# Linear attention with two expert layers: state products on four array quarters, next pair's first scores moved, the row sums' diagonal behind the forward scan, turned products read from PSUM

## The edit

- **Products read from PSUM.** `k_t` and `r_t` and ScalarE's copies into them are gone. `keys_of` reads banks 0 and 1, `receptance_of` banks 2 and 3, each with one instruction over both banks. The next turn into banks 0 and 1 waits for `key_s` (w) or for ScalarE's take of w (k).
- **One mask instruction** for both heads of a half.
- **`keys_of(n+1)`** stands between `own_of(n+1)` and mask half 1 instead of behind the carry.
- **`own_diagonal(n+1)`** waits for `prefix_of(n+1)`; the first `own_products` waits for `prefix_of(0)`. In the first pair `keys_of(0)` comes ahead of `prefix_of(0)`.
- **Four quarters.** Half 1's output has its heads swapped on the partitions (`y_of`: 64 (i ^ h)), and `mix_state` goes through both halves chunk by chunk, so four neighbouring products have four different quarters of the array. `to_rows` has a second form for the swapped half, `embeddings` makes 16 small products for 8, and the copies that make `to_rows` move from VectorE (`rows_matrix`) to ScalarE's start.
- **Order on TensorE.** `scores(n+1, 0)` follows `mix_state(n)`, and `rows_of(n, 0)` comes behind it.

```diff
...
@@ -232,7 +230,12 @@
     with ctx:
-        bank = [ctx.enter_context(nc.psum_tensor(f"bank{i}", [P, 512], F32)) for i in range(8)]
+        turn_banks = ctx.enter_context(nc.psum_tensor("turn_banks", [P, 2, 512], F32))
+        score_banks = ctx.enter_context(nc.psum_tensor("score_banks", [P, 2, 512], F32))
+        bank = [turn_banks[:, 0], turn_banks[:, 1], score_banks[:, 0], score_banks[:, 1]] + [
+            ctx.enter_context(nc.psum_tensor(f"bank{i}", [P, 512], F32)) for i in range(4, 8)]
 
...
@@ -589,8 +593,9 @@
 
+            pool.wait_ge(prefix_ok, 1)
+            own_products(0)
             pool.wait_ge(suffix_ok, 2)
-            own_products(0)
             own_times_u(0)
@@ -600,6 +605,7 @@
                     own_times_u(n + 2)
+                pool.wait_ge(prefix_ok, n + 2)
                 own_diagonal(n + 1)
@@ -649,22 +655,15 @@
 
-            def take(n, name):
-                if name == "w" and n >= 2:
+            def take(n):
+                if n >= 2:
                     act.wait_ge(prefix_ok, n - 1)
-                if name == "k" and n >= 2:
-                    act.wait_ge(key_ok, n - 1)
-                if name == "r" and n >= 2:
-                    act.wait_ge(rec_ok, n - 1)
                 if n == 0:
                     act.wait_ge(decay_set, 2)
                 for x in range(2):
-                    act.wait_ge(turned, turn_no(n, name, x) + 1)
-                    src = bank[x + (2 if name == "r" else 0)][:, 0:HALF * P].rearrange("q (c t) -> q c t", c=HALF)
-                    half = slice(HALF * x, HALF * (x + 1))
-                    dst = (k_t if name == "k" else r_t)[:, n % 2, half] if name != "w" else \
-                        decay[:, n % 2, 1:].rearrange("q (c t) -> q c t", c=CH)[:, half, 0:P]
-                    act.copy(dst, src).then_inc(taken, 1)
+                    act.wait_ge(turned, turn_no(n, "w", x) + 1)
+                    act.copy(decay[:, n % 2, 1:].rearrange("q (c t) -> q c t", c=CH)[:, HALF * x:HALF * (x + 1), 0:P],
+                             bank[x][:, 0:HALF * P].rearrange("q (c t) -> q c t", c=HALF)).then_inc(taken, 1)
 
@@ -720,22 +719,29 @@
             act.activation(emb_s[:, 2:3], emb_s[:, 1:2], ACT.Sqrt).then_inc(emb_root, 1)
-            take(0, "w")
-            take(0, "k")
+            take(0)
+            act.wait_ge(consts, 1)
+            act.wait_ge(rows_clear, 1)
+            for x in range(2):
+                for i in range(2):
+                    rows = slice(64 * (i ^ x), 64 * (i ^ x) + D)
+                    act.copy(to_rows[rows, x, :, D * i:D * (i + 1)],
+                             ident[rows, rows].unsqueeze(1).broadcast_to([D, PAIRS, D])).then_inc(emb_ready, 1)
+            act.wait_ge(emb_turned, 1)
+            for i in range(2):
+                rows = slice(64 * i, 64 * i + D)
+                act.copy(to_rows[rows, :, :, PW:], bank[7][rows, 0:2 * PAIRS * E].rearrange(
+                    "q (x p e) -> q x p e", x=2, p=PAIRS)).then_inc(emb_ready, 1)
             act.wait_ge(zeroed, 4)
-            take(0, "r")
             total_of(0)
-            take(1, "w")
+            take(1)
             for n in range(ALL):
                 key_rows_of(n)
-                if n + 1 < ALL:
-                    take(n + 1, "k")
                 if n + 2 < ALL:
-                    take(n + 2, "w")
+                    take(n + 2)
                 if n:
                     tokens_of(n - 1, 1)
                 if n + 1 < ALL:
-                    take(n + 1, "r")
                     spread_of(n)
...
@@ -967,22 +961,27 @@
 
+            def turned_half(banks):
+                return banks[:, :, 0:HALF * P].rearrange("q x (c t) -> q x c t", c=HALF)
             def keys_of(n):
                 dve.wait_ge(suffix_ok, n + 1)
-                dve.wait_ge(taken, k_turns(n))
+                dve.wait_ge(turned, k_turns(n))
                 if n >= 2:
                     dve.wait_ge(scored, 2 * (n - 1))
                     dve.wait_ge(rows_turned, n - 1)
-                dve.tensor_tensor(key_s[:, n % 2], k_t[:, n % 2], products[:, n % 2, 0, :, 1:P + 1], ALU.mult
+                dve.tensor_tensor(key_s[:, n % 2].rearrange("q (x c) t -> q x c t", x=2), turned_half(turn_banks),
+                                  products[:, n % 2, 0, :, 1:P + 1].rearrange("q (x c) t -> q x c t", x=2), ALU.mult
                                   ).then_inc(key_ok, 1)
 
             def receptance_of(n):
-                dve.wait_ge(taken, r_turns(n))
+                dve.wait_ge(turned, r_turns(n))
                 dve.wait_ge(prefix_ok, n + 1)
                 if n >= 2:
                     dve.wait_ge(mixed, 2 * (n - 1))
                     dve.wait_ge(scored, 2 * (n - 1))
-                dve.tensor_tensor(rec_s[:, n % 2], r_t[:, n % 2], products[:, n % 2, 1, :, 0:P], ALU.mult
+                dve.tensor_tensor(rec_s[:, n % 2].rearrange("q (x c) t -> q x c t", x=2), turned_half(score_banks),
+                                  products[:, n % 2, 1, :, 0:P].rearrange("q (x c) t -> q x c t", x=2), ALU.mult
                                   ).then_inc(rec_ok, 1)
@@ -997,10 +996,9 @@
                     dve.wait_ge(own_ready, n + 1)
-                for i in range(2):
-                    dve.copy_predicated(score[:, n % 2, HALF * h:HALF * (h + 1), i],
-                                        later[:, :, :].bitcast(I32),
-                                        bank[2 + i][:, 0:HALF * P].rearrange("q (c t) -> q c t", c=HALF)).then_inc(masked, 1)
+                dve.copy_predicated(score[:, n % 2, HALF * h:HALF * (h + 1)].rearrange("q c i t -> q i c t"),
+                                    later[:, :, :].bitcast(I32).unsqueeze(1).broadcast_to([P, 2, HALF, P]),
+                                    turned_half(score_banks)).then_inc(masked, 1)
 
@@ -1052,20 +1050,21 @@
             suffix_of(0)
+            keys_of(0)
             prefix_of(0)
-            keys_of(0)
             receptance_of(0)
             suffix_of(1)
             dve.wait_ge(consts, 4)
             for n in range(ALL):
                 mask(n, 0)
-                if n + 1 < ALL and n:
-                    own_of(n + 1)
                 if n == 0:
                     own_of(0)
+                elif n + 1 < ALL:
+                    own_of(n + 1)
+                if n + 1 < ALL:
+                    keys_of(n + 1)
                 mask(n, 1)
                 if n == 0:
-                    rows_matrix()
                     own_of(1)
@@ -1077,7 +1076,6 @@
                 if n + 1 < ALL:
-                    keys_of(n + 1)
                     receptance_of(n + 1)
...
@@ -1399,11 +1398,12 @@
                     s = turn_no(n, name, x)
-                    if name == "r":
-                        if n and x == 0:
-                            pe.wait_ge(masked, 4 * n)
-                    elif s >= 2:
-                        pe.wait_ge(taken, s - 1)
+                    if name == "r" and n:
+                        pe.wait_ge(masked, 2 * n)
+                    if name == "k":
+                        pe.wait_ge(taken, 2 * n + x + 1)
+                    if name == "w" and n:
+                        pe.wait_ge(key_ok, n)
                     for j in range(HALF):
...
@@ -1444,15 +1444,17 @@
             def y_of(h, i, c):
-                return bank[5 - h][64 * i:64 * (i + 1), c * P:(c + 1) * P]
+                return bank[5 - h][64 * (i ^ h):64 * (i ^ h) + 64, c * P:(c + 1) * P]
 
 
             def mix_values(n, h):
                 s = 2 * n + h
                 if n == 0:
                     pe.wait_ge(zeroed, 4)
-                pe.wait_ge(masked, 2 * s + 2)
+                pe.wait_ge(masked, s + 1)
                 if h:
@@ -1467,27 +1469,29 @@
 
-            def mix_state(n, h):
+            def mix_state(n):
                 pe.wait_ge(state_ready, n + 1)
                 for c in range(HALF):
-                    m = HALF * h + c
-                    for i in range(2):
-                        rows = slice(64 * i, 64 * (i + 1))
-                        if m:
-                            ins = pe.matmul(y_of(h, i, c), state[rows, n % 2, m - 1], rec_s[rows, n % 2, m],
-                                            start=False, stop=(c == HALF - 1))
-                ins.then_inc(mixed, 1)
+                    for h in range(2):
+                        m = HALF * h + c
+                        for i in range(2):
+                            rows = slice(64 * i, 64 * (i + 1))
+                            if m:
+                                ins = pe.matmul(y_of(h, i, c), state[rows, n % 2, m - 1], rec_s[rows, n % 2, m],
+                                                start=False, stop=(c == HALF - 1))
+                        if c == HALF - 1:
+                            ins.then_inc(mixed, 1)
 
             def rows_of(n, h):
                 s, p = 2 * n + h, n % PAIRS
                 if s == 0:
-                    pe.wait_ge(emb_ready, 2)
```

(15 more changed lines are left out.)

41 lines of the change are left out of this document (16 added, 25 removed).

## The computation

```python
def _attn_ref(r, k, v, w, u):            # B, H, S, D = 4, 8, 768, 48
    state = np.zeros((B, H, D, D)); y = np.zeros_like(r)
    for t in range(S):
        kt, vt, rt, wt = (k[:, :, t], v[:, :, t], r[:, :, t], w[:, :, t])
        cur = np.einsum('bhd,bhe->bhde', u[None] * kt, vt)
        y[:, :, t] = np.einsum('bhd,bhde->bhe', rt, state + cur)
        state = wt[:, :, :, None] * state + np.einsum('bhd,bhe->bhde', kt, vt)
    return y
```

## Where the time went without the edit

| | us |
|---|---|
| median of 3 runs | 758.86 (757.75 to 759.08) |
| the profiled execution | 756.63 |
| its span, first to last instruction | 754.9 |
| busy: PE, DVE, ACT, POOL | 704.2, 427.8, 301.8, 128.7 |
| granted TensorE clock, mean | 0.984 |

### Its profile

One profiled execution on the slowest core, in us unless ns is written; L12 is line 12 of the kernel. 1 busy time (PEld: TensorE's weight loads), 2 busy tenths in 40 slices (PEclk: granted clock), 3 DMA queues, 4 the chain that ended last, 5 costly groups with the idle time before them and its releaser, 6 DMA issues.

```text
span 754.9 us, 12856 instructions
## 1 busy us (share of the span) xinstructions
PE 704.2 (93%) x4778; PEld 631.0 (84%) x4778; DVE 427.8 (57%) x647; ACT 301.8 (40%) x642; POOL 128.7 (17%) x120
## 2 busy tenths in 40 slices
PE   6798897888589999999999999999999999999995
PEld 6687786777479999999999998898888988989885
DVE  7899999998676666564544545324324333242231
ACT  4466665665365765553443443202112022021110
POOL 4742443341152220000000000020010100201102
PEclk9999999999699999999999999999999999999999
DMA  8966675561177555434334320010000000100001
GB/s 177 198 146 132 133 153 123 122 176 33 31 214 227 175 175 169 144 87 143 106 86 142 105 63 1 0 43 1 11 33 1 32 10 1 43 0 11 32 0 43
DMA packets 148680, 66.44 MB, mean 88 GB/s; under 512 B 119560, under 2 KB 146320, under 8 KB 148624
## 3 DMA queue, kind: packets, MB, share of 16 engines
q1 hardware_dynamic: 131024, 51.13, 26.9%
q0 software_dynamic: 3072, 9.54, 4.0%
q10 hardware_dynamic: 14528, 5.03, 2.5%
HBM read 56.14 MB, written 9.54 MB: 87 GB/s over the span
## 4 chain that ended last, share of the span: by engine, by line
PE 78%; DVE 10%; issue 8%; POOL 1%; DMA 1%; SPq 1%; ACT 0%; DVEq 0%; POOLq 0%
PE bank L1377 23%; PE bank L1379 23%; PE bank L1378 23%; PE bank L1422 3%; PE bank L1477 2%; DVE score L1001 2%; PE bank L1489 1%; DVE bank L1008 1%; DVE products L954 1%; PE bank L1558 1%; DVE rec_s L985 1%; DVE state L1017 1%; PE bank L1409 1%; PE bank L1432 1%; DMA x_got<-x_tokens,slot_tok 1%
## 5 line engine op out<-in xcount | busy, mean ns | idle before, releaser
L1377 PE MATMUL bank<-bh,mh 128*128 128x512 f32 x324 | 127.4, 393 | 0.0
L1379 PE MATMUL bank<-bh,ml 128*128 128x512 f32 x324 | 126.7, 391 | 0.0
L1378 PE MATMUL bank<-bl,mh 128*128 128x512 f32 x324 | 125.7, 388 | 0.0
L635 POOL DMA_INDIRECT out_dram<-o_put,slot_tok x24 | 25.2, 1051 | 438.8 <-DVE o_put L1347 438.8
L1356 DVE TENSOR_TENSOR g<-bank,g 128x512 f32<-128x512 f32 x36 | 24.9, 692 | 122.6 <-ACT g L882 122.6
L1298 DVE SCALAR_TENSOR_TENSOR hl<-bank,hh 128x432 fp32r<-128x432 f32 x64 | 38.8, 607 | 73.2 <-ACT hh L835 71.8
L1379 PEld LDWEIGHTS bank<-bh,ml 128*128 128x128 f32 x324 | 60.6, 187 | 14.3
L882 ACT COPY g<-bank 128x512 f32<-128x512 f32 x36 | 21.1, 587 | 127.0 <-PE bank L1379 127.0
L1378 PEld LDWEIGHTS bank<-bl,mh 128*128 128x128 f32 x324 | 60.8, 188 | 13.1
L1377 PEld LDWEIGHTS bank<-bh,mh 128*128 128x128 f32 x324 | 60.9, 188 | 12.4
L1377 PE MATMUL bank<-xh,w1h 128*128 128x432 f32 x192 | 70.5, 367 | 0.5 <-DVE xl L1258 0.5
(11 more groups left out here) (200 smaller groups left out, 1385.2 us busy)
## 6 DMA issues: line engine op xcount, KB each, us to landing
w_raw<-in_moe_w_dram SPq DMA_DIRECT2D x77, 384.0 KB, 3.3
raw_w<-in_w_dram SPq DMA_DIRECT2D x32, 144.0 KB, 3.4
raw_r<-in_r_dram SPq DMA_DIRECT2D x32, 144.0 KB, 3.0
vals<-in_v_dram SPq DMA_DIRECT2D x32, 144.0 KB, 3.0
x_tokens<-x_rows ACTq DMA_DIRECT2D x32, 144.0 KB, 2.9
raw_k<-in_k_dram SPq DMA_DIRECT2D x30, 144.0 KB, 3.3
w_raw<-in_moe_w_out_dram SPq DMA_DIRECT2D x3, 384.0 KB, 3.2
w_more<-in_moe_w_dram SPq DMA_DIRECT2D x2, 384.0 KB
```

Source lines behind the costliest of these rows:

```text
L635: pool.indirect_dma_start(out=out, out_offset=bass.IndirectOffsetOnAxis(ap=slot_tok[:, n:n + 1], axis=0), in_=o_put[:, n % SB, :], in_offs ...
L1377: pe.matmul(dst, sh, mh_, start=first, stop=False)
L1378: pe.matmul(dst, sh, ml_, start=False, stop=False)
L1379: return pe.matmul(dst, sl_, mh_, start=False, stop=last)
```

## On the chip

Change in run time: -2.2%.

The changed kernel takes 741.56 us (median; 739.84 to 744.01) against 758.97 (757.75 to 759.35) for the kernel before, a ratio of 0.978, 95% interval 0.9765 to 0.9800. It is 17.4 us faster; 19.9 had been predicted (739.0, range 734 to 748). The profiled execution took 742.08 us (736.7 predicted), its span is 740.3 (735.0), its mean granted clock 0.98.

What follows compares the result with a forecast made beforehand. VectorE, 95% busy, was taken to bound the recurrence. Terms of -16.9 us (13 periods), -2.9 (ahead of pair 1), -0.95 (pair 14) and +1.0 (tail) gave -19.8, taken as 19.9: 739.0 us, range 734 to 748.

Steps and rivals of the forecast that it cites:

- Step 1: GpSimd's select waits for the forward scan, which falls from 2.77 to 1.77 us: -1.00 us per plain pair.
- rival A: The select meets the suffix scan instead and costs up to 1.0 us per pair, 752 us in all; chance 0.08.
- Step 2: keys_of moves into the wait before the second mask: -0.48 us per plain pair, covered by 0.1 to 0.2 us.
- rival B: TensorE feeds tight operand waits late; turn of k 0.5 us late each pair gives 745.5 us; chance 0.14.
- Step 3: One mask of 768 elements for two of 384: 0.98 us, step 0.88, -0.14 us per plain pair for both masks.
- Step 4: key_s and rec_s read PSUM: +0.02 us for both per plain pair, bounds 0 to +0.1 each.
- Step 5: New TensorE waits behind key_s delay the key-value products, so the carry waits: +0.09 us per plain pair.
- Step 6: State products on four quarters: loads between 0.6 and 1.07 us, 0.6 taken; not on the path either way.
- first_of: In pairs 5, 9 and 13, right behind the state, it meets the select: +0.7 us each, 2.1 together.
- Ahead of pair 1: Prologue, with GpSimd's first products started earlier: pair 1's first mask at 29.6 for 32.50 us, -2.9 us.
- rival D: TensorE's granted clock drops to its lower level in every pair, 6 us more each, 816 us; chance 0.03.
- The tail: ScalarE's last spread_of queues behind a later row pass, the last key rows behind it: +1.0 us (0 to 1.5).

Runs made afterwards that it cites:

- experiment 1: Kernel before with only the select's wait for the forward scan: 752.51 us (758.62 beside it); changed kernel without that wait: 753.03 us (742.72 beside it).
- experiment 3: Changed kernel with ScalarE copying the turned r to SBUF again, so rec_s has two SBUF operands: 747.92 us (0.985 to the kernel before).
- after_two_quarters: Changed kernel without the swap of heads in half 1, so all state products use the same two quarters: 745.96 us (0.983 to the kernel before).
- experiment 6: Changed kernel with the row pass of the pair before put ahead of the turn of w on TensorE: 740.08 us (0.976 to the kernel before).
- experiment 2: Changed kernel timed again (742.72 us) and with fillers that move the raw tiles' addresses (740.76, 741.75); kernel before with a 64-byte filler: 764.74 us.
- after_aligned: Changed kernel with a filler of 96 bytes per partition, raw tiles at 0 past 256: 741.75 us.
- after_pad: Changed kernel with a filler of 1664 bytes per partition, raw tiles back at 32 past 256: 740.76 us.
- improved: Changed kernel with 96-byte filler, experiment 6's order, rec_s ahead of batch work, last spread_of behind last key rows, GpSimd's first products a scan earlier: 734.95 us.
- experiment 7: The run of improved, several alterations at once against the changed kernel: 734.95 us (0.970 to the kernel before).

## Looking back

### Why the prediction was right, and where its terms were off

**The bound** was read rightly: VectorE was 95% busy before and is 98% busy now, and what was taken from it came off the period.

**Step 1, the scan.** Right in size (2.77 to 1.77 in each pair) and in its cause (experiment 1). The slack to the suffix scan was put at 0.1 to 0.2 us and is 0.27; rival A didn't come in any of the 13 periods. It did come once ahead of them (below). That `rec_s` would cost nothing beside the select was taken from a rule and not from a row; it came out (0.95 us), and experiment 3 shows that it would have cost 0.44 us per plain pair with the operand in SBUF.

**Step 2, the keys.** Right: no idle time before the second mask or before `key_s`, and the cover that I put at 0.1 to 0.2 us is as thin as that: in `after_two_quarters` it is gone and the period grows at once (rival B's mechanism).

**Step 3, the masks, was mis-sized.** A single mask of 768 elements takes 1.04 us with a step of 0.93 and 0.91, not 0.98 with 0.88. I had worked it out from one instruction of 384 elements and a slope taken from other operations; one for two saves 0.06 us per pair (steps of 0.93 and 0.91 for 0.93 and 0.97), where I had taken 0.14. The two instructions took 1.04 and 1.07 together in the earlier trace rows. This is 0.08 us per pair, and the two small operations ahead of the scan step 0.46 for 0.42. Together 0.12 us per pair, 9.17 for 9.05, or 1.6 us in 13 periods.

**Step 4, PSUM.** Right: `key_s` and `rec_s` at 0.94 to 0.96, ScalarE 70.12 us busy in the periods for 90.99.

**Step 5, the wait ahead of the carry.** Right: the carry starts 1.78 us behind the scan, 0.09 of it waiting as predicted, and experiment 6 shows whose wait it is.

**Step 6, the quarters.** The size was right (0.63 us at the end of 0.6 to 1.07 that I took), the conclusion wrong. I looked at who waits for the scores, which have cover, and not at what is queued behind them on TensorE: rows, keys, turn of k, `key_s`. It didn't hurt the number since I had taken 0.6; at 1.07 it would have been 3.5 us. That is luck, since I had called the two values equal for the time.

**`first_of`** meets the select as predicted, for less. VectorE in pair 5:

```profile
76.12 0.64 DVE L1035 TENSOR_TENSOR maxed<-maxed,expert_no 128x48 f32<-128x48 f32 x1
```

It takes 0.64 us, for 0.21 in the last pair, where no select runs; so +0.43 and not +0.7, three times: 0.8 us better than predicted. The select runs from 75.16 to 76.71 here. The operation starts 0.6 us ahead of its end, not 0.75 as I had it, and its own 0.2 us lie within that.

**Ahead of pair 1** I was 1.4 us too hopeful, 31.02 for 29.6. TensorE's, GpSimd's and VectorE's timeline there:

```profile
13.45 0.88 PE L1409 MATMUL turn_banks<-ident,raw_w 128*128 128x128 f32 x6 [3.29 <-DMA raw_w<-in_w_dram]
```
```profile
24.72 1.75 POOL L567 TENSOR_TENSOR rku<-raw_r,raw_k 128x576 f32<-128x576 f32 x1 [2.50 <-DMA raw_r<-in_r_dram]
26.54 1.41 POOL L572 TENSOR_TENSOR rku<-rku,u_row 128x576 f32<-128x576 f32 x1
27.90 3.02 POOL L589 TENSOR_SCALAR_AFFINE_SELECT score<-own 128x1536 f32<-128x1536 f32 x1
```
```profile
27.02 2.55 DVE L948 TENSOR_TENSOR_SCAN products<-decay,back_set 128x774 f32<-128x774 f32 x1
31.02 1.01 DVE L999 COPY_PREDICATED score<-later,score_banks 128x768 f32<-128x768 int32 x1 [1.45 <-POOL score L589]
```

TensorE's turn waits 3.29 us for raw w, GpSimd's products 2.50 us for raw r; behind that late product the suffix scan takes 2.55 us for 1.77, the select behind the scan 3.02 for 1.55, and the mask waits for it. This is rival A's block, once, set off by the transfers. VectorE's scans themselves were ahead of my reckoning (ends at 25.25 and 29.57 for 26.4 and 30.0); what came late is the select. With the addresses put back the mask comes at 30.02 and 29.34 (experiment 2), around my 29.6. So one step that failed was one that I hadn't made: I took the transfers as they were, while the new place of `to_rows` moved the tiles that they write. Pair 1's period is 9.96 for the 9.24 that the same terms give, where `fore_set` takes 1.11 us beside a GpSimd product that again came late (it had waited 1.63 us for raw r).

The transfers are not the whole of it. With them on time pair 1's period is no better, 9.92 and 10.77 us, and pair 2's first mask stands at 39.94 and 40.11, where my terms give 38.84. There GpSimd's product is on time and so meets the forward scan, which takes 2.68 and 2.69 us. TensorE then sits idle for the state, 2.18 and 2.84 us, its clock falls, and `key_s` waits for the turn of k. The stretch from 28 to 30 us of `after_aligned` (clock 0.56), and VectorE's line:

```profile
28.00:30.00 2.00, 2.00 (x16) 1.78 (x16) 2.00 (x2) 0.96 (x3) 0.49 (x1) 0.56 1.17 233
```
```profile
32.53 0.96 DVE L974 TENSOR_TENSOR key_s<-turn_banks,products 128x768 f32<-128x768 f32 x1 [1.56 <-issue]
```

In `after_pad` the clock is 0.50 there and the wait 0.69 us. This is rival D's mechanism, in one pair. In `improved` TensorE had been idle for 0.88 us at that point, the clock is 1.00, and `key_s` doesn't wait.

**The tail** lost 1.29 us for 1.0. ScalarE's and VectorE's timeline of pair 15:

```profile
167.61 1.49 ACT L680 ACTIVATE no_use<-products 128x1548 bf16<-128x1548 f32 x1 [0.43 <-issue]
...
169.10 0.56 ACT L687 COPY key_rows<-bank 128x512 f32<-128x512 f32 x1
```
```profile
170.75 0.66 DVE L1006 TENSOR_TENSOR_SCAN bank<-total,bank 128x240 f32<-128x240 f32 x1 [1.59 <-PE bank L1442]
```

The sum of products stands in front of the last key rows, and the carry waits 1.59 us behind it, as predicted; with it moved the wait is 0.54 us and the end 1.09 us shorter (experiment 7, where TensorE's new order stands in the same stretch).

**The sum.** The errors ahead of the last routing operation are 1.4 (first stretch), 1.35 (periods: 1.4 from the mask and small operations in twelve of them, 0.7 from pair 1, less 0.8 from `first_of`) and 0.3 (tail), 3.1 us together. The median is 2.6 us above the forecast; the 0.5 us less are chance, as 17.4 us by medians against 16.7 by profiles up to that operation are. The forecast's own range, 737 to 742.5, held the time, though near its end: the second timing of the same kernel, 742.72, lies just outside. Rivals C and E didn't come, nor D in the changed kernel's 13 periods, where the clock stayed at 1.00.

### What to carry to other kernels

Where two engines exclude each other, moving the one to where the other works from PSUM is worth more than moving it alone: here 5 to 6 us of the gain went again with that one operand back in SBUF. For a step on an engine that isn't the bound, follow the whole queue behind it until it meets the bound, not only its own reader.
